# A later start of the second MLP, and five PSUM banks shared through 24 items

**Profiler page.** The page is one execution under the profiler, slowest core; times in us unless marked ns, Lnnn a source line. Parts: engine busy times, 40 slices in busy tenths (PEclk is TensorE's granted clock), DMA queues, the critical chain, the costliest instruction groups (busy, mean ns, idle before and its releaser), DMA issues.

```text
span 1116.2 us, 18675 instructions
## 1 busy us (share of the span) xinstructions
PE 1099.4 (98%) x5157; PEld 916.8 (82%) x5157; DVE 912.2 (82%) x1456; ACT 918.1 (82%) x1745; POOL 844.0 (76%) x1231
## 2 busy tenths in 40 slices
PE   9989999999999999999999999999999999999998
PEld 9967888888788887888788887888788888888886
DVE  3777888888788888888788878888788878888876
ACT  3266888888788888888888888888888888888887
POOL 3555888888788787788788787788788788788770
PEclk9998999999999999999999999999999999999999
DMA  9700000000000000000000000000000000000000
GB/s 369 279 1 1 1 19 20 1 19 19 2 18 19 0 19 19 0 18 19 1 18 19 0 19 19 0 19 18 1 18 19 0 19 19 0 19 9 10 1 18
DMA packets 11841, 30.44 MB, mean 27 GB/s; under 512 B 1568, under 2 KB 8192, under 8 KB 11264
## 3 DMA queue, kind: packets, MB, share of 16 engines
q1 hardware_dynamic: 11776, 29.79, 7.5%
HBM read 23.40 MB, written 6.39 MB: 27 GB/s over the span
## 4 chain that ended last, share of the span: by engine, by line
PE 89%; issue 3%; ACT 3%; DVE 3%; DMA 0%; ACTq 0%; SPq 0%; DVEq 0%
PE ps_h L587 8%; PE ps_y L550 8%; PE ps_h L589 8%; PE ps_h L568 8%; PE ps_h L588 8%; PE ps_o L618 7%; PE ps_h L569 7%; PE ps_y L551 7%; PE ps_y L552 7%; PE ps_o L619 7%; PE ps_o L620 7%; PE ps_h L455 2%; PE ps_job L433 1%; PE ps_o L481 1%; ACT sb_g_hi L689 1%
## 5 line engine op out<-in xcount | busy, mean ns | idle before, releaser
L1027 POOL TENSOR_TENSOR sb_g_lo<-sb_square,sb_g_hi 128x500 fp32r<-128x500 f32 x380 | 484.6, 1275 | 31.7
L891 DVE SCALAR_TENSOR_TENSOR ps_h<-sb_square,ps_h 128x500 f32<-128x500 f32 (+1 forms) x400 | 272.0, 680 | 111.4 <-ACT sb_square L681 109.2
L689 ACT ACTIVATE sb_g_hi<-ps_h 128x500 fp32r<-128x500 f32 (+1 forms) x400 | 235.8, 590 | 119.3 <-DVE ps_h L891 104.8
L873 DVE SCALAR_TENSOR_TENSOR sb_g_lo<-ps_h,sb_g_hi 128x500 fp32r<-128x500 f32 (+1 forms) x400 | 270.8, 677 | 40.3 <-ACT sb_g_hi L689 30.9
L878 DVE TENSOR_SCALAR sb_below<-ps_h 128x500 f32<-128x500 f32 (+1 forms) x380 | 256.5, 675 | 11.1 <-PE ps_h L569 10.3
L710 ACT ACTIVATE sb_relu<-ps_h 128x500 f32<-128x500 f32 (+1 forms) x400 | 235.5, 589 | 20.5 <-PE ps_h L589 11.0
L719 ACT ACTIVATE sb_square<-sb_relu 128x500 f32<-128x500 f32 (+1 forms) x400 | 246.5, 616 | 0.6
L681 ACT ACTIVATE sb_square<-sb_below 128x500 f32<-128x500 f32 (+1 forms) x380 | 234.7, 618 | 0.0
L1025 POOL TENSOR_SCALAR sb_g_hi<-sb_square 128x500 fp32r<-128x500 f32 x380 | 229.0, 603 | 0.0
L1024 POOL TENSOR_TENSOR sb_gate<-sb_ones 1x1 f32<-1x1 f32 x380 | 70.9, 186 | 158.3 <-ACT sb_square L719 157.3
L550 PE MATMUL ps_y<-sb_g_hi,sb_w_out_hi 128*128 128x500 f32 (+1 forms) x400 | 162.1, 405 | 3.6 <-DVE sb_y L912 1.9
(11 more groups left out here) (109 smaller groups left out, 1275.2 us busy)
## 6 DMA issues: line engine op xcount, KB each, us to landing
sb_q_ring<-in_q SPq DMA_DIRECT2D x25, 250.0 KB, 2.7
sb_kv_ring<-in_k SPq DMA_DIRECT2D x12, 512.0 KB, 9.0
sb_kv_ring<-in_v SPq DMA_DIRECT2D x12, 512.0 KB, 15.6
out<-sb_out_ring SPq DMA_DIRECT2D x24, 250.0 KB, 2.1
sb_w_stage<-in_moe_w_out SPq DMA_DIRECT2D x2, 1024.0 KB, 11.5
sb_w_stage<-in_moe_w_in SPq DMA_DIRECT2D x1, 1024.0 KB, 17.4
sb_w_in<-in_moe_w_in SPq DMA_DIRECT2D x1, 1024.0 KB, 17.7
out<-sb_out_ring SPq DMA_DIRECT2D x1, 240.0 KB, 2.0
```

The lines of the kernel that those rows point to most:

```text
L689: nc.scalar.activation(g1_hi[:, place % SPLIT_RING, 0:width(n)], h1_bank(n, place), ACT.Relu).then_inc(g1_hi_ready, 1)
L873: nc.vector.scalar_tensor_tensor(g1_lo[:, slot, 0:columns], h1_bank(n, place), 0.0, as_f32(g1_hi[:, slot, 0:columns]), ALU.max, ALU.subtra ...
L891: nc.vector.scalar_tensor_tensor(h, square1[:, place % WORK_RING, 0:width(n)], 1.0, h, ALU.min, ALU.add).then_inc(g1_summed, 1)
L1027: nc.gpsimd.tensor_tensor(g2_lo[:, place % SPLIT_RING, 0:columns], square, as_f32(hi), ALU.subtract).then_inc(g2_split, 1)
```

**Timings so far.**

| | us |
|---|---|
| median of 3 runs | 1117.23 (1114.91 to 1117.51) |
| the profiled execution, its own time | 1118.42 |
| its span in the trace | 1116.2 |
| TensorE busy | 1099.4 (98% of the span) |
| ScalarE / VectorE / GpSimd busy | 918.1 / 912.2 / 844.0 |
| mean granted clock | 0.995 |
| one VectorE sum of an item (L891) | 0.680 |
| one VectorE split of an item (L873) | 0.677 |
| one ScalarE rounding of an item (L689) | 0.590 |

**Task.**

```python
def _attn_ref(q, k, v, agents):
    a2k = sm(agents, k)            # sm: softmax of the scaled scores
    agent_v = a2k @ v
    q2a = sm(q, agents)
    return q2a @ agent_v
...
h = x @ w_in                       # first MLP
g = np.where(h >= 1, h, np.where(h <= -1, 0.0, (h + 1) ** 2 / 4))
x = g @ w_out
...
h = x @ w_in                       # second MLP
r = np.maximum(h, 0.0)
out = (s * (r * r) + b) @ w_out
```

**Patch.** MLP2 begins at place 8 of the second chunk instead of place 4, and stays four items further behind MLP1 to the end. The shared first items are 24 instead of 20. All of them use five banks (before, only the first 16 did), and the banks are taken in the order h1, h2, h1, h2, h1. The first two items of MLP2 get a wait for the last item of MLP1 that used their bank.

```diff
-MLP2_DELAY = LAG1 + 2
+MLP2_DELAY = LAG1 + 6
...
-FIRST_ITEMS = 20
+FIRST_ITEMS = 24
...
+        first_banks = [h1_ps[0], h2_ps[0], h1_ps[1], h2_ps[1], h1_ps[2]]
...
         def h1_bank(n, place):
 
-            if isinstance(n, int) and n < TILES:
-                return (h1_ps + h2_ps)[n % FIRST_BANKS][:, 0:W]
+            if sharing(n):
+                return first_banks[n % FIRST_BANKS][:, 0:W]
             return h1_ps[place % H1_BANKS][:, 0:width(n)]
 
+        def last_first(bank):
+
+            return max(m for m in range(FIRST_ITEMS) if first_banks[m % FIRST_BANKS] is bank)
+
         def h1_before(n):
 
-            if not isinstance(n, int) or n >= TILES + H1_BANKS:
+            if sharing(n):
+                return n - FIRST_BANKS + 1
+            if not isinstance(n, int) or n >= FIRST_ITEMS + H1_BANKS:
                 return n - H1_BANKS + 1
-            if n < TILES:
-                return n - FIRST_BANKS + 1
-            return 1 + max(m for m in range(TILES) if m % FIRST_BANKS == n % H1_BANKS)
+            return last_first(h1_ps[n % H1_BANKS]) + 1
...
                         at_least(pe, relu2_ready, n - H2_BANKS + 1)
+                        if isinstance(n, int) and n < H2_BANKS:
+                            pe.wait_ge(g1_split, last_first(h2_ps[n]) + 1)
```

**Outcome.** The edit hardly moved the run time (-0.41%).

| | before | after |
|---|---|---|
| median of 11 runs, us | 1115.21 (1114.40 to 1118.35) | 1111.41 (1108.89 to 1114.28) |
| ratio, with its 95% interval | | 0.9959 [0.9947, 0.9971] |
| profiled execution, its own time | 1118.42 | 1111.10 |
| its span | 1116.2 | 1108.9 |
| TensorE busy | 1099.4 | 1092.9 |

The change saves 0.41%, about 4.6 us (the two medians alone are 3.8 us apart). The same matmuls are executed (5157 in both). Line 568 of before is line 573 after, 587 is 594, 550 is 555, 689 is 696.

What follows compares the result with a forecast made beforehand. TensorE was taken to bound nearly the whole run. Terms -5.2 + 4.7 - 1.0 = -1.5 us, with 0.8 us taken back for the clock, gave 1116.5 us, range 1113.3 to 1119.3; within 0.3% had chance 0.73.

Steps and rivals of the forecast that it cites:

- The start's size: Items 16 to 24: five banks end the bank waits, item 20 starts near 93.4 and item 24 comes 5.2 us earlier.
- The gaps without MLP2 work: Items 20 to 23: no MLP2 work fills TensorE, so an estimated 2.2 us an item; gaps can bring the slow clock.
- The bill: After item 24: 21 matmuls that the kernel before has done by then are still to be done, costing 4.7 us.
- The clock: Gaps between items 20 and 23 can bring the slow clock again, dense work starting on it; 0.8 us taken back.
- the wait for y's low part: MLP2's wait, 1.0 us in all, should go because MLP2 starts four places later.

**Why the forecast of no change was wrong.**

The main cause of the gain is at the jumps back of the chunk loop. ScalarE stalls there while its program is fetched, and the chunk behind the jump is longer: 42.51 us before and 41.70 after, where all others take 41.16. Six jumps at 0.81 us are 4.9 us, as much as the kernel gained in all (0.9959 of the time, interval 0.9947 to 0.9971, about 4.6 us). With the loop written out and no jumps, the changed kernel (0.9934 of the time of before, interval 0.9916 to 0.9952) was no faster than the kernel before written out (0.9917, interval 0.9894 to 0.9939): start and tail cancel.

Point by point:

- The start's size was forecast right. Five banks through item 23 were to bring item 20 from 11.2 to 7.6 us behind item 16, and item 24 from 21.8 to 16.6 us. Measured: 7.4 and 16.7 us, 5.1 us gained between items 0 and 24 (forecast 5.2). The gaps without MLP2 work were seen too: TensorE waits up to 1.03 us for a split.
- Each part of the change needs the other at the start. With five banks but MLP2 at its old place, item 20 came as early (7.4 us behind item 16), and MLP2's first product then waited 1.60 us for y's low part.
- The bill was forecast at 4.7 us. The tail grew by 5.53 us, four items of 1.38 us, and three matmuls less between items 24 and 48 (0.7 us) leave 4.8 us. Right.
- The clock was forecast to cost 0.8 us. The slow clock did come back, for 3.4 us (granted 0.51 from 96.8 to 100.2 us). By the distances of the matmuls, 0.42 us for 0.23, it cost about 1.5 us (an estimate), nearly all of it ahead of item 24 and so within the 16.7 us above. The kernel before had more of it: 6.8 us at 0.50, about 3.1 us by the same estimate. So some 1.6 us of what the start gained are a shorter slow clock and not banks, which the forecast did not say. It belongs to the two starts and is not chance as far as the profiles show: all three kernels with the start of before had 6.8 us of it behind item 16, all five with the new start 3.4 us.
- The forecast had nothing for the place where MLP2 now begins. Items 24 to 48 took 0.45 us more with 0.7 us less work, and these 1.1 us are all in item 24: 3.57 us for 11 matmuls that take 2.49 us elsewhere. Only about 0.2 us of it is the clock; the rest goes with waits for splits of MLP1, as the first product of MLP2, which starts 0.65 us behind the matmul ahead of it where 0.23 is usual.
- The step that failed is the wait for y's low part, put down as 1.0 us. The mechanism was named, its size was not: the idle time of the row, 0.17 us, was taken for the loss. The item that holds it is 0.42 us longer than in other chunks, 2.5 us over six jumps, and 0.44 us more in the last chunk with MLP1, where item 4 fell from 2.88 to 2.44 us. That makes 2.9 us for the 1.0. With MLP2 one place later instead of four, item 4 took 2.48 us as well: one place is enough.
- The forecast had nothing for the other part. Item 1 behind a jump fell from 2.84 to 2.52 us, 1.9 us over six. This comes not from the order of the work but from where ScalarE's loop ends in its program: at instruction 706 before and 701 after. At 706 ScalarE's program seems to run over a boundary just ahead of the jump (inferred from when the fetches come): a fetch of 8 KB starts 0.56 us before the one that the jump needs, and the stall is 2.0 to 2.2 us instead of 1.64 to 1.84. The changed kernel with 5 harmless instructions more, which put the end back to 706, had a fetch 0.53 us ahead again, a stall of 1.97 to 2.11 us and item 1 at 2.78 us again; its loop took 869.51 us against 867.62. So 1.9 us of the gain are an accident of the layout.
- That the shorter stall would have helped the kernel before was not borne out: with its loop's end moved to 716 the stall was short, but item 2 took 3.30 us instead of 3.06, and the kernel took 0.9999 of the time. The 1.9 us are there only with the later MLP2.
- The base of the forecast was high. It started from 1117.23 us, the median of three runs; over 11 runs the kernel before has 1115.21. A forecast of 0.7 us less would have stood at 1114.5 on that base; the other 3 to 4 us are the loop's.

The Trainium skill, page "Runtime: NRT & Kernel Launch", section "Instruction fetch mechanics", says that a taken branch whose target is not in the part of the program that the engine holds has to wait for a fetch of it. The traces agree: a fetch begins with each stall, and the stall goes when the loop is written out. The page gives blocks of 16 KiB; the fetches at ScalarE's jumps here are 8 KB each (their queue moved 51 packets, 0.42 MB, in the kernel before), and the measurement decides.

**What to carry to other kernels.**

Price a wait by how much longer its item is than the same item where nothing waits, not by the idle time in the row. In a kernel with a rolled loop, compare the pass behind each jump with the others before anything else: here the six jumps cost 8.1 us of 1115, and writing the loop out gave 0.83%, twice what the change gave. A result of a few us in such a kernel can hang on where the loop ends in the program, so test it with some harmless instructions more before it is put down to the change.

**What the runs showed of the hardware.**

- ScalarE's jump back cost a stall of 1.64 to 2.23 us in every rolled kernel, with an 8 KB fetch of program at its beginning (within 0.3 us). A fetch 0.3 to 0.6 us ahead of that one went with 1.94 to 2.23 us (in one stall with 1.84), one 1.0 us or more ahead, or none, with 1.64 to 1.94 us. That the two fetches hold each other up is the likeliest reading, and was not measured by itself.
- TensorE's jump left no gap in its matmuls: the items just ahead of it and just behind it took 2.47 and 2.50 us, as in chunks without a jump (2.50 and 2.49). The loss came through ScalarE and VectorE.
- The start before item 0 came in times of about 55.8 and 58.2 us (once 64.4) with the same program up to there, by how long TensorE scored the keys at half pace (36 or 62 matmuls in 7.1 us). In each trace the first clock record stands where the pace doubles or ahead of the scores (4.4 to 11.1 us); ahead of that record the clock's column prints 1.00 without knowing it.
- The half clock around item 0 (3.4 us of it) came in some executions and not in others, for 1.6 us between items 0 and 16. Of the kernel before, five runs with a mean granted clock of 0.999 took 1112.2 to 1112.9 us, and those with 0.994 or 0.995 took 1115.2 to 1118.3. So the start and the clock together make the spread of the runs of one kernel.
